# One run instead of two for the weighted sum of a head, in bucketed attention ahead of two expert layers

## What was changed

At step 0 of a head all 24 key blocks of the weighted sum of the head before are issued; at step 1 there are none. Nothing else is changed: the order of the scores, the place of the copy on ScalarE and all waits stay.

```diff
@@ -1309,8 +1309,8 @@
                         ahead = t >= T - 3
                         if not (end and ahead):
                             scores((c + 3) % (2 * T), h + 1 if ahead else h, 2 * T * g + c + 3, g + (p if ahead else 0))
-                        if t < 2 and not begin:
-                            weighted(h - 1, 1 - p, t * (KB // 2), KB // 2, g if p else g - 1)
+                        if t == 0 and not begin:
+                            weighted(h - 1, 1 - p, 0, KB, g if p else g - 1)
                         if begin and t == 0:
                             bits_of_head(1, 1)
                         if begin and t in (1, 2, 5):
```

## The program it belongs to

```python
q_bucket = sum((q @ proj > 0) * powers)          # k_bucket likewise
scores = scale * q @ k.T
scores = where(q_bucket == k_bucket, scores, -1e9)
attn = exp(scores - max(scores))
attn = attn / (sum(attn) + 1e-9)
x = attn @ v                                     # the weighted sum
# then: capacity-limited routing of 1536 tokens to 8 experts, relu(x @ w1) @ w2,
# and (h * sigmoid(h)) @ w_out with h = x @ w_in
```

## Baseline

| What | Value |
|---|---|
| time, median of 3 runs | 756.09 us (754.25 to 757.13) |
| the profiled execution: its time, its span | 754.96 us, 753.2 us |
| TensorE busy over the span | 732.1 us (97%) |
| VectorE, ScalarE, GpSimd busy over the span | 467.8, 262.1, 155.4 us |
| in the stretch from 100 to 140 us (attention): TensorE, VectorE, ScalarE busy | 40.00, 34.45, 30.95 us |
| granted clock of TensorE in that stretch | 1.00 |

### One profiled run, no edit

The page is one execution under the profiler, slowest core; times in us unless marked ns, Lnnn a source line. Parts: engine busy times, 40 slices in busy tenths (PEclk is TensorE's granted clock), DMA queues, the critical chain, the costliest instruction groups (busy, mean ns, idle before and its releaser), DMA issues.

```text
span 753.2 us, 19354 instructions
## 1 busy us (share of the span) xinstructions
PE 732.1 (97%) x7785; PEld 633.8 (84%) x7793; DVE 467.8 (62%) x1088; ACT 262.1 (35%) x546; POOL 155.4 (21%) x192
## 2 busy tenths in 40 slices
PE   8899999999998999999999999999999999999996
PEld 5688888888876599999999999888887888788885
DVE  4788888888899989779679523633234333343331
ACT  4777787777852121221222123210122101311011
POOL 4634655565550101101101110000002000100002
PEclk9999999999999999999999999999999999999999
DMA  7275465556430355436336477200001000000001
GB/s 149 54 168 133 115 161 134 136 132 153 122 94 3 116 201 203 141 125 234 129 131 221 154 269 263 74 1 0 1 1 56 0 0 0 28 28 0 0 0 56
DMA packets 59106, 75.07 MB, mean 100 GB/s; under 512 B 28752, under 2 KB 43088, under 8 KB 58160
## 3 DMA queue, kind: packets, MB, share of 16 engines
q1 hardware_dynamic: 56560, 67.15, 30.3%
q0 software_dynamic: 2208, 7.21, 2.9%
q10 hardware_dynamic: 288, 0.01, 0.0%
HBM read 64.92 MB, written 6.29 MB: 95 GB/s over the span
## 4 chain that ended last, share of the span: by engine, by line
PE 91%; DVE 4%; issue 2%; ACT 2%; POOL 1%; DVEq 0%; POOLq 0%; ACTq 0%
PE quad_ps L1549 17%; PE quad_ps L1449 11%; PE quad_ps L1437 11%; PE quad_ps L1265 9%; PE score_ps L1532 8%; PE quad_ps L1532 8%; PE side_ps L1374 3%; PE quad_ps L1206 3%; PE quad_ps L1234 3%; PE score_ps L1248 2%; PE side_ps L1248 2%; PE score_ps L1249 2%; PE side_ps L1249 2%; PE quad_ps L1274 1%; PE quad_ps L1212 1%
## 5 line engine op out<-in xcount | busy, mean ns | idle before, releaser
L1549 PE MATMUL quad_ps<-y_s,w_in_s 128*128 128x512 f32 x576 | 137.9, 390 | 2.7 <-DVE y_s L1155 2.0
L1549 PEld LDWEIGHTS quad_ps<-y_s,w_in_s 128*128 128x128 f32 x576 | 108.0, 188 | 26.1 <-DVE y_s L1155 2.8
L1173 DVE TENSOR_TENSOR gate<-quad_ps,sig 128x512 f32<-128x512 f32 x48 | 33.2, 692 | 145.9 <-ACT sig L653 145.9
L529 ACT ACTIVATE att_area<-att_area 128x768 f32<-128x768 f32 x96 | 90.1, 939 | 47.9 <-DVE att_area L866 47.5
L653 ACT ACTIVATE sig<-quad_ps 128x512 f32<-128x512 f32 x48 | 28.7, 598 | 210.5 <-PE quad_ps L1549 210.5
L1437 PE MATMUL quad_ps<-area,experts_w 128*128 128x192 f32 x512 | 96.1, 335 | 1.9 <-ACT area L613 1.6
L1449 PE MATMUL quad_ps<-area,experts_w 128*128 128x192 f32 x512 | 87.2, 328 | 0.0
L1437 PEld LDWEIGHTS quad_ps<-area,experts_w 128*128 128x128 f32 x512 | 81.8, 190 | 2.7 <-ACT area L613 2.7
L1449 PEld LDWEIGHTS quad_ps<-area,experts_w 128*128 128x128 f32 x512 | 82.9, 190 | 0.0
L1532 PE MATMUL score_ps<-w_out_s,gate_s 128*128 128x512 f32 x288 | 72.6, 390 | 0.0
L1532 PE MATMUL quad_ps<-w_out_s,gate_s 128*128 128x512 f32 x288 | 72.6, 389 | 0.0
(11 more groups left out here) (180 smaller groups left out, 1153.6 us busy)
## 6 DMA issues: line engine op xcount, KB each, us to landing
experts_w<-in_moe_w SPq DMA_DIRECT2D x15, 2048.0 KB, 8.5
att_area<-in_v SPq DMA_DIRECT2D x64, 192.0 KB, 3.7
experts_w<-in_moe_w_in SPq DMA_DIRECT2D x8, 512.0 KB, 5.5
w_out_raw<-in_moe_w_out SPq DMA_DIRECT2D x4, 1024.0 KB, 7.9
experts_w<-in_k SPq DMA_DIRECT2D x16, 192.0 KB, 3.3
experts_w<-in_q SPq DMA_DIRECT2D x16, 192.0 KB, 3.5
k_bits<-k_parts SPq DMA_DIRECT2D x16, 192.0 KB, 3.4
x_rows<-att_area SPq DMA_DIRECT2D x8, 384.0 KB, 2.9
```

The source lines that it names most:

```text
L529: nc.scalar.activation(probs[c % 3], probs[c % 3], ACT.Exp, scale=-1.0, bias=neg_max[:, c:c + 1], accum_out=row_sum[:, c:c + 1]).then_inc( ...
L1173: nc.vector.tensor_tensor(gate[:, :], layer_ps[f % 2][:, 0:GT], sig[:, :], ALU.mult).then_inc(s_mul, 1)
L1549: done = nc.tensor.matmul(layer_ps[f % 2][:, 0:GT], w_in_s[:, a, w_cols], y_s[:, c, b, :], start=(c == 0 and a + b == 0), stop=(c == DC - ...
```

## A guess before measuring

The prediction took TensorE to bound the attention stage. It added 15.6 us of delay over heads 1 to 13 to 756.1 us, giving 771.7, about 772 us, range 765 to 776.

## Measured

The kernel now needs 2.8% more time.

The kernel takes 776.53 us (776.21 to 777.23, 4 runs) against 755.57 us before (4 runs): ratio 1.0281, 95% interval 1.0264 to 1.0299, so 21 us slower. The profiled execution took 777.23 us, with a span of 775.5 us. The prediction was slower, 772 us, range 765 to 776: right in direction, and the time lies just above the range.

A forecast was written before the change was run, and what follows sets the result against it.

The forecast's parts named there:

- TensorE bounds the stage, so a wait on it counts in full: Attention stage: TensorE busy all 40 us from 100 to 140 us, so savings count only if no wait replaces them.
- One switch from small to full matmuls saved per head, 4.2 us in all: Weighted sum on TensorE: one of two switches per head goes, saving 0.28 us of idle, 4.2 us over 15 heads.
- The transposes wait for the copy and start 1.2 us later, and nothing is won back: Transposes of the head after next, heads 1 to 13: wait for ScalarE's later copy, 13 x 1.2 = 15.6 us added.
- The last two heads cost nothing to 1 us each: Last two heads of the attention stage: put at nothing to 1 us each.
- The other side, about 752 us, if only the saved switches remained: Attention stage: copy still soon after the weighted sum, or later slack absorbs the delay; faster by over 0.5% given 0.04.

## Review

### Why the time rose by 21 us, and where the prediction fell short

**The main cause.** With all 24 key blocks at step 0, the scores tile of step 1 starts 4.09 us after the run's start instead of 2.13. Everything that hangs on this tile is 1.9 us late, and ScalarE's queue has the copy of the weighted sum behind this tile's exponential, though the copy's own input is long ready. TensorE reuses the copied banks and waits for it: 12 waits, 13.4 us in the profiled execution. With the copy put ahead of the exponential the kernel took 765.99 us instead of 776.53 (10.5 us back); with the same edit in the kernel with two runs nothing changed (754.92 us against 754.64 of the kernel before, measured beside it). With the single run kept but put behind the scores tile of step 1 it took 758.96 us. So 17.6 of the 21 us hang on the place of the run ahead of the tile. Of them 10.5 go with the order on ScalarE; the other 7 go with the late tile itself, whose trace with the copy first shows the wait for a free scores buffer (0.36 us a head) and one for the later copy of k (0.36 us). The last 3 to 4 us stay with the single run even behind that tile, which then waits for its buffer itself.

**TensorE bounds the stage, so a wait on it counts in full.** Right: TensorE was busy 100 of the 100 us from 100 to 200 us before and 91.1 after, with 732 us of work in both.

**One switch from small to full matmuls saved per head, 4.2 us in all.** Right in kind: there is one idle of 0.28 us behind the run instead of two. The Trainium skill has a rule of this kind (TensorEngine Tiling (Array Packing), section Tiling Modes, Key Properties: "Mode switching requires drain"); by that rule merging saves one drain, and the trace agrees with 0.28 us of idle on the weight loads behind each run of 32-row matmuls. The size was too large: from the start of the single run to the scores behind it there are 4.09 us where the two halves took 2.13 each, so 0.17 us a head are saved and not 0.28. These savings lie inside the measured 1.36 us per head. The kernel with the run behind the scores tile has the saved switch too and is 0.25 us a head slower than before, since a wait of 0.36 us for a scores buffer takes its place.

**The transposes wait for the copy and start 1.2 us later, and nothing is won back.** The mechanism was right, both sizes were small. The first weight load of the transposes starts 8.20 us after the run's start, not 7.8, so 1.64 us later than before (its matmul 1.54 us). Three steps each had a tenth more than the prediction gave them: the run with its end 4.09 us instead of 3.99, the exponential to the copy 1.06 instead of 0.94 (its accumulator is read out in between), the end of the copy to the first transpose 0.24 instead of 0.1; the handover from the minimum to the exponential adds 0.04. And 0.27 us are won back behind the transposes: from them to the next run it is 6.51 us instead of 6.76, mostly since the x rows need no longer wait for ScalarE's copy of k. Net 1.36 us a head over 13 heads: 17.7 us where 15.6 were forecast. The prediction had no word for the wait for a free scores buffer (0.36 us); it costs nothing here, since the copy ends later anyway, and counts only once the copy is moved.

**The last two heads cost nothing to 1 us each.** This is the step that failed: it was given without a reason, and the sum added nothing for it. They cost 4.0 us up to the routing. Head 14 lost 1.33 us, as the heads before it, although it has no such transposes: the four filler matmuls of its step 3 wait for the same copy (0.88 us). Head 15 lost 2.90 us. The row transposes ahead of the routing wait for the copy and start 1.26 us later, and behind its stand of 2.21 us TensorE came back with a granted clock of 0.52 and 0.50 instead of 1.00; the stretch up to the next weighted sum took another 1.64 us. With the last pair alone put back to two runs the kernel took 773.12 us, 3.4 less, and the clock stayed at 1.00 there. Whether every execution has this fall of the clock isn't shown; one of each kernel was traced.

**The range.** 765 to 776 us; the measured 776.53 is 0.5 us above it. In the spans of the two profiled executions the forecast 15.6 us became 22.3: 2.1 more from the mis-sized delay per head, 4.0 from the last pair, 0.7 later. The medians differ by 21.0, since the profiled execution of after was 0.7 us above its median and that of before 0.6 below. With the last pair priced, the forecast would have stood at about 775 or 776 us.

**The other side, about 752 us, if only the saved switches remained.** It did not come: that needs the copy to run soon after the weighted sum and a scores buffer free in time. Even with the copy first the kernel was at 765.99 us.

What stays open: how the remaining 8.6 us over 13 heads with the copy first divide between the wait for the scores buffer and the later copy of k. The rows of one head give 0.26 us up to the transposes and 0.42 between them and the x rows; no kernel removed one of the two alone.

### What to carry to other kernels

Here two short runs around a unit of work that feeds other engines were worth more than one long run ahead of it. Before merging, follow the unit that is pushed back through each in-order queue, and look for work of another chain queued behind it. An instruction whose input is ready can still be late because of the one ahead of it. Price the heads or iterations at the edges of a loop separately: any wait on the same copy counts, whatever it guards, and behind a stand of TensorE the clock can be lower for a while, as it was here behind 2.21 us.

### What the runs showed of the hardware

- After the change TensorE, at a granted clock of 1.00 and fully busy up to 242.9 us, stood for 2.21 us and was given 0.50 to 0.52, the 1.2 GHz level, for the work from 245.1 to 248.5 us, on 1.00 again by 248.5. The same place with a stand of 0.58 us showed no fall, neither in the kernel before nor with the last pair put back. The 12 stands of 1.1 us after the change didn't lower it either (1.00 from 34 to 230 us). The Trainium skill has the gate as activity-driven (TensorE: Matmul & The Clock Gate, Part 1, What's actually happening: half rate is the default and activity releases it), and the trace agrees with these two levels.
- The length of one stand alone didn't decide it. At 25 to 27 us TensorE stood for 0.80 and 0.90 us before the change, and the clock was 1.00 from 25 to 30 us. With the single run behind the scores tile it stood for 0.81 and 0.91 us at the same two places, and the clock was 0.54 from 27.2 to 30.9 us; the six transposes behind the second stand took 1.43 us instead of 0.88. Before the change the clock was also 0.50 from 242 to 244 us, with TensorE busy all that time.
- A first full-array matmul of 512 columns behind a run of 32-row matmuls or behind a wait shows 0.50 us where the same shape in a stream shows 0.40 (after the change, in the head that starts its run at 165.03 us: at 169.12, 171.15 and 169.93 us).
